# Attention sums laid over a PSUM bank boundary, and input transposes padded to 128 rows, in a kernel of attention and two expert networks

## The chip, the cores and the metric

One Trainium2 chip, one of its cores. The metric is device time in microseconds: 784.9 us is the median of three executions of the kernel before (784.49 to 786.37). A profiled execution of the same kernel is what the rows below come from.

## The reference

Three stages follow each other. The first is attention with a memory, for 2 batches, 8 heads, 576 positions and head size 64; the second and third are dense networks over the 1152 resulting tokens. Only the first is touched by the change.

```python
scores = (q @ k.T) / 8, causal mask, row maximum taken off
a = exp(scores);  a /= a.sum(-1) + 1e-9
local = a @ v
q_p = phi(q)                       # phi(x) = where(x > 0, x, exp(x) - 1) + 1
mem_out = (q_p @ M_prev) / (q_p @ z_prev + 1e-6)
g = 1 / (1 + exp(-beta))
attn = g * mem_out + (1 - g) * local
# second stage: ((x @ w1) * (x @ w2)) @ w3 @ w_out
# third stage: sum over 4 experts of p_e * (relu(x @ w1_e) @ w2_e)
```

## The kernel before

Every matrix product is made in fp32r from operands that are split into a high and a low part (names ending in `_hi` and `_lo`). In the trace ScalarE writes the high part (L469, the helper `copy`), VectorE the rest (L661, the helper `rest`).

The attention stage goes over eight pairs of heads, the steps n = 0 to 7, each with 576 query positions: five blocks of 128, the last of which has 64 rows in use (`QT` = 5, `LAST` = 64, `S` = 576, `HALF` = 288). The two heads of a pair, a = 0 and a = 1, follow each other within a step. The order on every engine is written out by hand; engines meet at semaphores. The order on TensorE within a step, with its lines:

- `transposes(phi3, 4)` (L931): the features phi of the step, five blocks, into PSUM banks 4 and 5. It waits for `phin_made`, which GpSimd gives after it has scaled phi (L426).
- `scores` of head 1 (L950, mask L956), `prob_transposes` of head 0 (L965) and `w_products` (L938, a product of weights needed later) in turn, then `recall(n, 0)` (L977): phi times the memory, the first part of the sum for head 0.
- a wait until the last rest of head 0's probabilities is made, then `k_transposes` and `q_transposes` of the next step (L931, the inputs k into banks 4 and 5, q into banks 0 and 1), and `attend(n, 0)` (L991): probabilities times values, added to the sum.
- `prob_transposes` of head 1 with `scores` of the next step's head 0 and `w_products` in turn, `recall(n, 1)`, two groups of weight transposes (L1007), `attend(n, 1)`.

The head sum lies in PSUM banks 6 and 7, 288 queries in each. `recall` makes 2 x 2 matmuls into it (two halves of the queries, low and high part), `attend` 8 x 2: for key block j only queries from 128 j on count, so the pieces are 288 and 288, 160 and 288, 32 and 288, 192, 64 columns wide. When it is done, ScalarE copies half of the partitions out (`low_rows`, L469, x 576 on 64 partitions) and VectorE adds the other half (`sum_rows`, L753).

Behind the q transposes stands a chain on the other engines: ScalarE copies k (two instructions) and q out of PSUM, VectorE makes their rests (L661 twice, L679), then the last row sums of head 1 (`invert_rowsums`, L731 and L733); GpSimd then scales the last two blocks of head 1's probabilities (`normalize`, L436 twice). `phi_rest` (L691, VectorE, the features of the next step from the freshly loaded q, both inputs in SBUF) stands in VectorE's order behind the first maximum (L740) and the first probability rest of the second half of the step. Then GpSimd makes phi times z (L415), scales v and M (L421, L423); VectorE sums (`phi_norm`, L695 on) and GpSimd scales phi (L426).

At the start VectorE clears a few tiles, among them the unused rows of q (`rows_made`, L664), v (L665), and more (L670 to L675); the first q transposes wait for the tiles of L671 (`zeros_made`).

Of the kernel before, what the change touches and what calls it, by code (L numbers as in the profile page):

```python
# [5 lines left out]
def memory_attention_two_moe_kernel(  # L6
# [35 lines left out]
    P = 128  # L42
    B, H, S, D = q.shape
# [9 lines left out]
    QT = 5  # L53
    LAST = S - 4 * P
    HALF = S // 2
# [21 lines left out]
    with ctx:  # L77
# [30 lines left out]
        phT = [t[:, O_PH:O_PH + S] for t in ht]  # L108
# [54 lines left out]

        def two_banks(b, rows=slice(0, P)):
            return ps[rows, b:b + 2, 0:HALF]

# [298 lines left out]
        def _(act):  # L467
            def copy(dst, src, scale=1.0):
                return act.activation(dst, src, ACT.Copy, scale=scale)  # L469
# [53 lines left out]
            def low_rows(n, a):  # L523
                act.wait_ge(u_done, n * 2 + a + 1)
                o = slice((1 - a) * D, (2 - a) * D)
                copy(low[a * D:(a + 1) * D], two_banks(6, o))\
                    .then_inc(low_copied, 1)

            def output_hi(n, hp, b):
# [128 lines left out]
        def _(dve):  # L658
# [3 lines left out]


            dve.memset(q_sb[LAST:P, 4 * P:], 0.0).then_inc(rows_made, 1)  # L664
            dve.memset(v_sb[:, :], 0.0).then_inc(dve_const, 1)  # L665
            dve.memset(rowsum[:, :], 1.0).then_inc(w_lo, 1)
            for a in range(2):
# [82 lines left out]
            def sum_rows(n, a):  # L750
                dve.wait_ge(low_copied, n * 2 + a + 1)
                r = slice(a * D, (a + 1) * D)
                dve.tensor_tensor(xsum[r, :].rearrange("p (h c) -> p h c", h=2), two_banks(6, r),  # L753
                                  f(low[r]), ALU.add).then_inc(x_summed, 1)

            def output_lo(n, hp, b):
# [168 lines left out]
        def _(pe):  # L925
            PASSES = ((1, 0), (0, 1), (0, 0))

            def transposes(src, b):
                for j in range(QT):
                    w = P if j < 4 else LAST  # L930
                    i = pe.transpose(ps_flat[:, b * 512 + j * P:b * 512 + j * P + w], src[0:w, j, :, :],  # L931
                                     ident[0:w, 0:w])
                return i

            def w_products(f0, f1):
# [33 lines left out]
            def recall(n, a, u_phi):  # L969

                pe.wait_ge(x_summed, 1 + n * 2 + a)
                if a == 0:
                    pe.wait_ge(t_lo, 1 + u_phi + 1)
                    pe.wait_ge(m_lo, n + 1)
                for h in range(2):
                    for x in (1, 0):
                        pe.matmul(ps[:, 6 + h, 0:HALF], mr[a], phT[x][:, h * HALF:(h + 1) * HALF],  # L977
                                  start=x == 1, stop=False)

            def attend(n, a, u0):  # L980

                pe.wait_ge(v_lo, n + 1)
                pe.wait_ge(t_lo, 1 + u0 + QT)
                for j in range(QT):
                    for h in range(2):
                        q0, q1 = max(j * P, h * HALF), (h + 1) * HALF
                        if q0 >= q1:
                            continue
                        for x in (1, 0):
                            last = x == 0 and (j == QT - 1 or (h == 0 and j == 2))  # L990
                            m = pe.matmul(ps[:, 6 + h, q0 - h * HALF:HALF], vr[a][:, j, :], pT[x][:, j, q0:q1],  # L991
                                          start=False, stop=last)
                m.then_inc(u_done, 1)

            def q_transposes(n):
                pe.wait_ge(ld_q, (n + 1) * 64)
                transposes(q3, 0).then_inc(qT_done, 1)
# [83 lines left out]
            pe.wait_ge(ident_made, 2)  # L1081
            pe.wait_ge(identb_made, 1)
            pe.wait_ge(zeros_made, 2)
            q_transposes(0)
            k_transposes(0)
            pe.wait_ge(x_lo, 1)
# [114 lines left out]
```

## Time and profile before

| | us |
|---|---|
| median of the runs | 784.9 |
| lowest and highest run | 784.49, 786.37 |
| span of the profiled execution, first to last instruction | 783.2 |
| TensorE busy (matmuls) | 746.9 |
| weight loads busy | 677.4 |
| VectorE busy | 340.9 |
| ScalarE busy | 272.1 |
| GpSimd busy | 116.9 |

The page gives the span of the profiled execution, not another total; the timed runs lie 1.3 to 3.1 us above that span. The attention stage ends some 235 us after the start; what follows is two dense stages in which TensorE has work nearly all the time. A weight load has a row of its own (engine PEld). Two rows of matmuls overlap, since each row covers an instruction from its start until its results have left the array; so the pace of a stream is read from start to start, not from the durations.

### The profile page before, as it was taken

How to read it: one execution, taken by the hardware profiler on the slowest of the kernel's cores; microseconds unless marked ns; L12 is line 12 of the kernel's file. 1: busy time of each engine (PE TensorE's matmuls, PEld its weight loads, DVE VectorE, ACT ScalarE, POOL GpSimd, SP SyncE). 2: the span in 40 equal slices, each digit the busy share in tenths (PEclk: the TensorE clock that was granted, in tenths of full speed). 3: DMA queues.
4: the chain of work that ended last, by engine and by line, in shares of the span. 5: the costliest groups of instructions: out<-in, count | busy, mean ns of one | idle time of the engine just before them, and what ended most of it. 6: DMA issues, size and time to landing. Idle time of an engine off the chain costs nothing.

```text
span 783.2 us, 11318 instructions
## 1 busy us (share of the span) xinstructions
PE 746.9 (95%) x4184; PEld 677.4 (86%) x4184; DVE 340.9 (44%) x614; ACT 272.1 (35%) x571; POOL 116.9 (15%) x137
## 2 busy tenths in 40 slices
PE   4789899999989999999999999999999999999998
PEld 3678777777779999999999888998889988899886
DVE  6788888878874221222342222422214222152111
ACT  4667767777662221221332201322003220042100
POOL 3255555455530000002000000000000000000000
PEclk9899999999999999999999999999999999999999
DMA  4431232122231000000330110301203002010011
GB/s 132 132 88 40 57 96 68 32 89 67 64 94 41 1 1 1 1 1 4 104 107 1 55 54 0 107 0 38 69 0 107 0 28 79 0 54 0 22 44 54
DMA packets 44171, 37.87 MB, mean 48 GB/s; under 512 B 32752, under 2 KB 33776, under 8 KB 44144
## 3 DMA queue, kind: packets, MB, share of 16 engines
q1 hardware_dynamic: 44144, 37.52, 16.3%
q8 instruction: 16, 0.26, 0.1%
q14 instruction: 11, 0.09, 0.0%
HBM read 35.15 MB, written 2.36 MB: 48 GB/s over the span
## 4 chain that ended last, share of the span: by engine, by line
PE 86%; DVE 5%; issue 3%; ACT 3%; SPq 1%; DMA 1%; DVEq 0%; POOL 0%; ACTq 0%; POOLq 0%
PE ps L1155 26%; PE ps L1166 25%; PE ps L1110 13%; PE ps L1123 6%; PE ps L991 4%; PE ps L950 3%; PE ps L938 3%; PE ps L965 2%; PE ps L931 2%; DVE ht_lo L661 1%; DVE negmax L740 1%; DVE wb_lo L661 1%; PE ps L1007 1%; ACT wb_hi L469 1%; ACT acc L513 1%
## 5 line engine op out<-in xcount | busy, mean ns | idle before, releaser
L639 ACT ACTIVATE ht_hi<-ps 128x384 fp32r<-128x384 f32 x96 | 47.3, 492 | 233.4 <-PE ps L1155 233.4
L1155 PE MATMUL ps<-xt_hi,wa_hi 128*128 128x384 f32 x384 | 128.3, 334 | 0.0
L1155 PE MATMUL ps<-xt_hi,wa_lo 128*128 128x384 f32 x384 | 128.3, 334 | 0.0
L1155 PE MATMUL ps<-xt_lo,wa_hi 128*128 128x384 f32 x384 | 128.3, 334 | 0.0
L1166 PE MATMUL ps<-wb_hi,ht_hi 128*128 128x512 f32 x288 | 112.1, 389 | 0.0
L1166 PE MATMUL ps<-wb_lo,ht_hi 128*128 128x512 f32 x288 | 112.1, 389 | 0.0
L1166 PE MATMUL ps<-wb_hi,ht_lo 128*128 128x512 f32 x288 | 112.0, 389 | 0.0
L901 DVE SCALAR_TENSOR_TENSOR ht_lo<-ps,ht_hi 128x384 fp32r<-128x384 f32 x96 | 53.4, 557 | 121.9 <-ACT ht_hi L639 121.9
L912 DVE SCALAR_TENSOR_TENSOR acc<-ps,dpe,acc 128x512 f32<-128x512 f32 x36 | 27.0, 751 | 154.1 <-PE ps L1166 154.1
L1155 PEld LDWEIGHTS ps<-xt_hi,wa_lo 128*128 128x128 f32 x384 | 72.1, 188 | 0.1
L1155 PEld LDWEIGHTS ps<-xt_lo,wa_hi 128*128 128x128 f32 x384 | 72.1, 188 | 0.1
L1155 PEld LDWEIGHTS ps<-xt_hi,wa_hi 128*128 128x128 f32 x384 | 72.1, 188 | 0.0
L661 DVE TENSOR_TENSOR ht_lo<-ps,ht_hi 128x512 fp32r<-128x512 f32 (+7 forms) x120 | 65.7, 559 | 13.9 <-ACT ht_hi L469 11.9
L469 ACT ACTIVATE ht_hi<-ps 128x512 fp32r<-128x512 f32 (+7 forms) x128 | 62.2, 504 | 23.5 <-PE ps L931 16.3
L436 POOL TENSOR_TENSOR acc<-acc,rowinv 128x128 f32<-128x128 f32 (+4 forms) x80 | 63.2, 818 | 37.1 <-DVE rowinv L733 37.1
L1166 PEld LDWEIGHTS ps<-wb_lo,ht_hi 128*128 128x128 f32 x288 | 54.1, 188 | 11.2
L1166 PEld LDWEIGHTS ps<-wb_hi,ht_hi 128*128 128x128 f32 x288 | 54.1, 188 | 11.2
L1166 PEld LDWEIGHTS ps<-wb_hi,ht_lo 128*128 128x128 f32 x288 | 54.1, 188 | 11.1
L513 ACT ACTIVATE acc<-ps,negmax 128x128 f32<-128x128 f32 (+4 forms) x80 | 45.6, 570 | 42.4 <-DVE negmax L740 42.2
L740 DVE TENSOR_REDUCE negmax<-ps 128x1 f32<-128x128 f32 (+4 forms) x80 | 42.9, 538 | 20.5 <-PE ps L956 19.7
L965 PE MATMUL ps<-ident,acc 128*128 128x128 f32 (+1 forms) x240 | 37.4, 276 | 14.7 <-DVE ht_lo L661 14.3
L965 PEld LDWEIGHTS ps<-ident,acc 128*128 128x128 f32 (+1 forms) x240 | 27.6, 144 | 25.5 <-DVE ht_lo L661 12.3
(130 smaller groups left out, 1303.8 us busy)
## 6 DMA issues: line engine op xcount, KB each, us to landing
stage<-in_moe_w_dram SPq DMA_DIRECT2D x48, 512.0 KB, 3.6
out_dram<-acc SPq DMA_DIRECT2D x9, 256.0 KB, 2.0
q_sb<-in_q_dram SPq DMA_DIRECT2D x16, 128.0 KB, 2.3
k_sb<-in_k_dram SPq DMA_DIRECT2D x16, 128.0 KB, 2.3
v_sb<-in_v_dram SPq DMA_DIRECT2D x16, 128.0 KB, 2.2
stage<-in_moe_w_out_dram SPq DMA_DIRECT2D x3, 512.0 KB, 4.6
z_sb<-in_z_prev_dram SPq DMA_DIRECT2D x8, 64.0 KB, 3.9
acc<-in_moe_w_out_dram SPq DMA_DIRECT2D x1, 512.0 KB, 5.4
```

Source lines behind the costliest of these rows:

```text
L436: pool.tensor_tensor(t, t, rowinv[0:w, 5 * a + i:5 * a + i + 1].to_broadcast([w, min(PW[i], S)]), ALU.mult).then_inc(prob_normed, 1)
L469: return act.activation(dst, src, ACT.Copy, scale=scale)
L513: act.activation(dst, src, ACT.Exp, bias=negmax[0:w, s:s + 1], accum_out=rowsum[0:w, s:s + 1]).then_inc(exp_done, 1)
L639: act.activation(ht[0][:, ff * T + t * NC:ff * T + (t + 1) * NC], ps[:, j % 4, 0:NC], ACT.Relu)\
L661: return dve.tensor_tensor(dst, src, f(hi), ALU.subtract)
L740: dve.tensor_reduce(negmax[0:w, s:s + 1], src, AX.X if i < 4 else AX.XY, ALU.max, negate=True)\
L901: dve.scalar_tensor_tensor(ht[1][:, w], ps[:, j % 4, 0:NC], 0.0, f(ht[0][:, w]), ALU.max, ALU.subtract).then_inc(h_lo, 1)
L965: m = pe.transpose(ps[:, 4 + i % 2, j * w:(j + 1) * w], prob[a][i][0:w, j * P:(j + 1) * P], ident[0:w, 0:w])
L1110: m = pe.matmul(ps[:, bank, 0:NC], w[x][:, c * F + ff * P:c * F + (ff + 1) * P], xt[y][:, c * T + t * NC:c * T + (t + 1) * NC], start=c == ...
L1123: m = pe.matmul(ps[:, 4 + d, 0:NC], w_cmb[x][:, ff * 512 + d * P:ff * 512 + (d + 1) * P], abT[t % 2][y][:, ff * NC:(ff + 1) * NC], start=f ...
L1155: m = pe.matmul(ps[:, j % 4, 0:NC], wa[x][:, c * F + ff * P:c * F + (ff + 1) * P], xt[y][:, c * T + t * NC:c * T + (t + 1) * NC], start=c ...
L1166: m = pe.matmul(ps[:, 4 + m_ % 3, :], ht[x][:, ff * T + m_ * P:ff * T + (m_ + 1) * P], wb[y][:, ff * 512:(ff + 1) * 512], start=ff == 0 an ...
```

## The change

Three edits. The head sum is laid out as one row of 576 columns that begins 128 columns before the end of bank 6, so queries 0 to 127 lie in bank 6 and 128 to 575 in bank 7; `recall` and `attend` cut at query 128, with widths 128 and 448 for `recall` and 128, 448, 448, 320, 192, 64 for `attend`, and the two readers take the same 576 columns through a new view, `attended`. The fifth block of every `transposes` call (q, k and phi) takes 128 rows, not 64. For that, the unused rows of k are cleared once at the start, and TensorE's first wait names that too.

```diff
+        O_U = 6 * 512 + 512 - P
+        def attended(rows):
+            return ps_flat[rows, O_U:O_U + S].rearrange("p (h c) -> p h c", h=2)
...
-                copy(low[a * D:(a + 1) * D], two_banks(6, o))\
+                copy(low[a * D:(a + 1) * D], attended(o))\
...
+            dve.memset(k_sb[LAST:P, 4 * P:], 0.0).then_inc(rows_made, 1)
...
-                dve.tensor_tensor(xsum[r, :].rearrange("p (h c) -> p h c", h=2), two_banks(6, r),
+                dve.tensor_tensor(xsum[r, :].rearrange("p (h c) -> p h c", h=2), attended(r),
...
             def transposes(src, b):
                 for j in range(QT):
-                    w = P if j < 4 else LAST
-                    i = pe.transpose(ps_flat[:, b * 512 + j * P:b * 512 + j * P + w], src[0:w, j, :, :],
-                                     ident[0:w, 0:w])
+                    i = pe.transpose(ps_flat[:, b * 512 + j * P:b * 512 + (j + 1) * P], src[:, j, :, :], ident[:, :])
...
-                for h in range(2):
+                for q0, q1 in ((0, P), (P, S)):
                     for x in (1, 0):
-                        pe.matmul(ps[:, 6 + h, 0:HALF], mr[a], phT[x][:, h * HALF:(h + 1) * HALF],
-                                  start=x == 1, stop=False)
+                        pe.matmul(ps_flat[:, O_U + q0:O_U + q1], mr[a], phT[x][:, q0:q1], start=x == 1, stop=False)
...
                 for j in range(QT):
-                    for h in range(2):
-                        q0, q1 = max(j * P, h * HALF), (h + 1) * HALF
-                        if q0 >= q1:
-                            continue
+                    for q0, q1 in ((0, P), (P, S)) if j == 0 else ((j * P, S),):
                         for x in (1, 0):
-                            last = x == 0 and (j == QT - 1 or (h == 0 and j == 2))
-                            m = pe.matmul(ps[:, 6 + h, q0 - h * HALF:HALF], vr[a][:, j, :], pT[x][:, j, q0:q1],
+                            last = x == 0 and (j == QT - 1 or q0 == 0)
+                            m = pe.matmul(ps_flat[:, O_U + q0:O_U + q1], vr[a][:, j, :], pT[x][:, j, q0:q1],
                                           start=False, stop=last)
...
+            pe.wait_ge(rows_made, 2)
             q_transposes(0)
```

## Rows read from the trace of the kernel before

**Rows 1.** Busy time by stretch: stretch, length, busy (xinstructions) by engine, granted clock, DMA.
```profile
core 0: us, PE busy (x) PEld busy (x) DVE busy (x) ACT busy (x) POOL busy (x), PEclk, DMA share, GB/s
156.10:182.20 26.10, 24.36 (x166) 20.30 (x165) 20.95 (x45) 18.76 (x47) 13.68 (x16) 1.00 0.27 78
235.00:783.00 548.00, 544.42 (x2872) 509.96 (x2871) 154.45 (x235) 109.86 (x190) 3.95 (x1) 1.00 0.11 35
```

**Rows 2.** Waits of the matmuls, 103.4 to 208.6 us (four steps): total, times, longest.
```profile
PE ps L965 <- DVE ht_lo L661: 5.4, 12, 0.6
PE ps L931 <- DVE ht_lo L661: 1.9, 4, 0.5
```

**Rows 3.** Timeline of the weight loads, k and q transposes: start, length, instruction.
```profile
142.70 0.42 PEld L931 LDWEIGHTS ps<-ident,k_sb 128*128 128x128 f32 x4 [0.76 <-issue]
143.29 0.14 PEld L931 LDWEIGHTS ps<-ident,k_sb 64*128 64x128 f32 x1 [0.17 <-issue]
143.49 0.42 PEld L931 LDWEIGHTS ps<-ident,q_sb 128*128 128x128 f32 x4
...
144.28 0.19 PEld L991 LDWEIGHTS ps<-ht_lo,ht_hi 128*128 128x128 f32 x1
```

**Rows 4.** The same view, two other runs of transposes.
```profile
152.28 0.63 PEld L965 LDWEIGHTS ps<-ident,acc 96*128 96x128 f32 x5
...
154.97 0.93 PEld L1007 LDWEIGHTS ps<-ident,stage 128*128 128x128 f32 x8
```

**Rows 5.** Chain of waits, whole span: shares of the 783.2 us by line.
```profile
by line: PE ps L1155 25.5%; PE ps L1166 25.0%; PE ps L1110 12.5%; PE ps L1123 6.4%; PE ps L991 3.5%; PE ps L950 3.5%; issue 3.5%; PE ps L938 3.3%; PE ps L965 2.4%; PE ps L931 2.1%; DVE ht_lo L661 1.5%; DVE negmax L740 1.3%; DVE wb_lo L661 1
```

**Rows 6.** Pieces of that chain in one step: start, length, line.
```profile
170.43 2.08 PE ps L991 x16
...
182.18 1.87 PE ps L991 x16
```

**Rows 7.** Timeline of ScalarE in the same step.
```profile
169.68 0.64 ACT L469 ACTIVATE ht_hi<-ps 64x576 fp32r<-64x576 f32 x1 [0.69 <-PE ps L931]
...
175.49 0.38 ACT L469 ACTIVATE ht_hi<-ps 128x256 fp32r<-128x256 f32 x1
```

**Rows 8.** Timeline of VectorE in the same step.
```profile
171.91 0.76 DVE L679 SCALAR_TENSOR_TENSOR ht_lo<-ps,ht_hi 128x576 fp32r<-128x576 f32 x1
...
174.01 0.29 DVE L740 TENSOR_REDUCE negmax<-ps 128x1 f32<-128x128 f32 x1 [1.07 <-PE ps L956]
...
174.41 1.43 DVE L691 SCALAR_TENSOR_TENSOR acc<-q_sb,acc 128x640 f32<-128x640 f32 x1
...
176.10 0.41 DVE L661 TENSOR_TENSOR ht_lo<-ps,ht_hi 128x256 fp32r<-128x256 f32 x1
...
178.63 0.37 DVE L731 TENSOR_SCALAR rowsum_eps<-rowsum 128x3 f32<-128x3 f32 x1
```

**Rows 9.** Timeline of GpSimd in the same step.
```profile
173.02 2.14 POOL L436 TENSOR_TENSOR acc<-acc,rowinv 128x512 f32<-128x512 f32 x2 [4.40 <-DVE rowinv L733]
...
177.72 1.25 POOL L421 TENSOR_TENSOR v_sb<-v_sb,gate_rest 128x640 f32<-128x640 f32 x1
...
182.45 1.26 POOL L426 TENSOR_TENSOR acc<-acc,norminv 128x640 f32<-128x640 f32 x1 [3.23 <-DVE norminv L700]
```

**Rows 10.** Line L691 over the whole span: shortest, median and longest, in ns.
```profile
L691 DVE SCALAR_TENSOR_TENSOR acc<-q_sb,acc x8: 810/1442/1446, 6.2 to 201.0; 128x640 f32<-128x640 f32 x8
```

**Rows 11.** Timelines of GpSimd and VectorE in the last step.
```profile
222.16 3.12 POOL L436 TENSOR_TENSOR acc<-acc,rowinv 128x512 f32<-128x512 f32 x2 [0.85 <-DVE rowinv L733]
...
222.66 1.62 DVE L661 TENSOR_TENSOR wa_lo<-stage,wa_hi 128x1024 fp32r<-128x1024 f32 x1 [0.58 <-ACT wa_hi L469]
```

**Rows 12.** Timelines of VectorE and GpSimd at the start.
```profile
0.83 0.17 DVE L664 MEMSET q_sb<- 64x128 f32 x1 [0.83 <-PEq L1188]
...
11.47 1.54 POOL L415 TENSOR_TENSOR k_sb<-acc,z_sb 128x640 f32<-128x640 f32 x1 [9.60 <-DMA m_sb<-in_M_prev_dram]
```

**Rows 13.** Timeline of the matmuls near 20 us; busy time by stretch after that.
```profile
20.70 0.83 PE L931 MATMUL ps<-ident,acc 128*128 128x128 f32 x5 [2.69 <-DVE ht_lo L661]
...
22.00:28.80 6.80, 4.28 (x21) 3.83 (x20) 4.28 (x9) 2.46 (x9) 0.00 (x0) 0.50 0.58 139
```

## The prediction

> **What bounds the kernel now.** I read the busy time by stretch first. From 235 us on TensorE is busy 544.42 of 548.00 us, and the change touches nothing there. In an attention step (26.10 us) it is busy 24.36 us [rows 1], so there the waits count. The waits of the matmuls show about 1.35 us a step for L965, which transposes probabilities (three waits), and 0.5 us before the k transposes (L931) [rows 2]. In each step VectorE ends them, so a cut on TensorE is only worth what the chains through VectorE let through. I therefore followed one step, 156 to 184 us, engine by engine.
>
> **Transposes.** Five transposes take 0.79 us from the first weight load to the next group's first (142.70 to 143.49, and 143.49 to 144.28). The 64-row load starts 0.17 us after the four before it have ended, and the load behind it 0.20 us after its own start [rows 3]. Runs without a 64-row block show no such gap: eight of 128 rows start (0.93 - 0.14) / 7 = 0.11 us apart, five of 96 rows 0.12 us apart [rows 4]. So the gap comes with the change of row count from 128 to 64 and back, not with the end of a group, and blocks of 128 rows should run through: five cost 0.50 to 0.55 us. I take 0.53 for each group, a cut of 0.26 (0.24 to 0.29), three groups a step: 0.52 for k and q together, 0.26 for phi. The end of a group moves less than the start of the next, since in an unbroken run a matmul starts one load behind its own: I take 0.10 us for the last k matmul (0.08 to 0.20).
>
> **Pieces of the sum.** The pace of wide matmuls comes from the chain's shares: L1155 is 25.5% of 783.2 us for 1152 matmuls of 384 columns, 0.173 us each; L1166 25.0% for 864 of 512, 0.227 us [rows 5]. That is 0.41 ns a column and 0.014 us a matmul, so 288 columns take 0.134, 320 0.147, 448 0.200 us (bounded by 0.173 and 0.227). Anything under some 230 columns goes at the pace of the loads, 0.11 us [rows 4]. `attend` before: 8 x 0.134 + 8 x 0.11 = 1.95 us; the chain has 2.08 and 1.87 for the two heads [rows 6]. After: 4 x 0.200 + 2 x 0.147 + 6 x 0.11 = 1.75, a cut of 0.19 (0.09 to 0.30). `recall` before 4 x 0.134 = 0.54, after 2 x 0.11 + 2 x 0.200 = 0.62: 0.08 us more (0.03 to 0.14). That of head 0 lies ahead of the 0.5 us wait [rows 2] and costs nothing while that wait lasts.
>
> By the Trainium skill, "TensorE: Matmul & The Clock Gate", Back-to-back issue gap, an isolated matmul costs N / 2.4 + 2.5 ns, so that only columns count; their number is unchanged, and the cut would be 0.01 us instead of 0.19. The 16 matmuls would then take 1.37 us, where the trace has 1.87 to 2.08 [rows 6], so I keep the pace of the loads; by the page the time below would be about 778, an estimate.
>
> **What gets through to the end.** First the pieces ahead of VectorE's L691 (phi). TensorE leaves the k wait at the same time and comes to the next scores 0.52 + 0.19 = 0.71 us earlier; those scores also wait for L679 [rows 8], which hangs on the k copies (first one at 169.68, [rows 7]) and moves by only 0.10, so I take 0.67. VectorE has waited 1.07 us for these scores at 174.01, so its maximum there and L691 behind it move by 0.67: L691 asks at about 173.75 instead of 174.41. GpSimd's two scalings, released by the row sums behind L679, move by 0.10.
>
> Now the point on which most depends. L691 takes 0.81 us alone but 1.42 to 1.45 in seven of eight steps [rows 10]. In the step read here it starts during the second scaling and ends at 175.84; that scaling ends at 173.02 + 2.14 = 175.16, and L691 needs 0.68 more [rows 8, 9]. So it stands still until GpSimd's instruction is over. At its new time it would ask while the first scaling still runs (half of the 2.14 us, 172.92 to 173.97). Rows 11 show what happens then: VectorE's subtraction asks at 222.66 during the first of two scalings, ends at 224.28, and the pair takes 3.12 us instead of 2.14. So VectorE got in between and the second scaling stood back. I expect the same: L691 ends at 173.97 + 0.68 = 174.65, 1.19 us earlier, and the second scaling at about 175.7, well before its transposes near 177.7.
>
> What is late next at L965 (176.56 before) is ScalarE's copy at 175.49, in order behind the exponential that hangs on the same maximum; it moves by 0.67, and VectorE's L661 at 176.10 stood 0.23 us behind its end [rows 7, 8]. So TensorE gets on 0.67 + 0.21 = 0.88 us earlier. Then something is given back: VectorE's L731 (178.63) was held 0.2 us by GpSimd's L421 (177.72, 1.25 us) [rows 8, 9]. L421 comes behind the late second scaling and L415 (1.54 us [rows 12], so it began at about 176.2): the two now begin at 175.7, and L421 moves by only 0.5 us. L731 moves by 0.88, so it is held 0.6. I carry 0.84 for the chain through it to GpSimd's L426, which ends at 183.71 [rows 9], about 0.1 us before phi's transposes could start. TensorE's own work saves another 0.19 - 0.08 = 0.11 there, and together I count 0.94 us at phi's transposes. Their own 0.26 comes on top: ScalarE and VectorE stand idle for them. **Per step 1.20 us.**
>
> Sum: steps 1 to 6 at 1.20 are 7.2; step 0, with weight splitting around it, 0.8; step 7 has no k and q, 0.2. **8.2 us**, against the profiled span from 783.2 to 775.0; the runs lie 1.3 to 3.1 us above the span, and I subtract the same from the median: **776.7 us**. The unknown sizes (448 columns, the gaps, how far L421 holds L731) move a step by 0.2 either way: 775.2 to 778.3.
>
> **Edits at nothing.** The new memset is one more like L664, 0.17 us (up to 0.36 with the gap to the next) [rows 12], ahead of the clearings that release the first q transposes; behind it the start waits 9.60 us for a DMA until 11.47 [rows 12], which covers it; uncovered 0.4 us. TensorE's new wait is on something cleared before what it already waits for, so nothing new queues behind it. The two readers read as many columns. The extra 64 PSUM columns of each fifth block lie in banks that the step's waits already keep free. No DMA is added or moved past another; the next loads only start earlier.
>
> **Rivals.**
> 1. *GpSimd keeps the port* (L691 comes too late for the first scaling, or waits for both). L691 then moves only with GpSimd, 0.10. Per step 0.10 + 0.11 + 0.26 = 0.47; seven steps 3.3, with step 7 3.5: **781.4**. For it: the margin is only about 0.2 us. Against: [rows 11].
> 2. *The change doesn't close the gap* around the fifth block, which would then belong to something other than its rows. Only `recall` and `attend` are left, 0.11 a step: **784.1**. Against: the 96-row run of [rows 4]. By the same page of the Trainium skill, LDWEIGHTS, a load's time hangs on its columns and not on its rows, which by itself would lead here; the loads do read 0.14 us either way, but the gap before them is outside that rule [rows 3].
> 3. *Slower: the clock falls.* With rival 1 the wait at L965 grows from 0.45 to about 1.1 us. TensorE's clock did fall once, to the half level (0.50 granted, 1.2 of 2.4 GHz) for 6.8 us, after waits such as one of 2.69 us [rows 13]. If such a stretch came in every step it would cost half of 6.8 us, 3.4; seven are 24, less 3.5: **805**. It decides where the wait passes what the clock bears; 0.6 us is borne [rows 1, 2].
>
> **How the numbers follow.** Forecast 0.68, rival 1 0.22, rival 2 0.05, rival 3 0.03; 0.02 is left for what I don't see. The range takes the forecast's 775.2 to 778.3 with a little below, and reaches to rival 1 with its own 0.5 us: 774.8 to 782.0. About 0.3% (2.4 us) is what a measurement here can tell from no change. Faster by more: the forecast and most of rival 1, 0.86. Within: 0.10, from rival 2 and the upper part of rival 1. Slower: 0.04.
>
> **What would show it.** Right: no gap before any L931 load, five loads in about 0.55 us; `attend` near 1.75 and `recall` near 0.62 us; L691 near 0.9 us, starting before the second scaling, and that scaling near 1.8 us; steps of about 24.9 us where 26.1 was. Wrong: L691 still at 1.4 us and a longer wait at L965 (rival 1); loads still 0.2 us apart at the fifth block (rival 2); a granted clock of 0.5 past 30 us (rival 3). 448 columns that take much more than 0.2 us would take the gain of `attend`.

## The result, and the profile of the changed kernel

| | before | after |
|---|---|---|
| median of the runs, us | 785.63 (784.49 to 786.76, 4 runs) | 778.02 (776.81 to 780.27, 4 runs) |
| ratio to before, 95% interval | | 0.9888 [0.9863, 0.9913] |
| span of the profiled execution, us | 783.2 | 778.4 |
| first matmul of the dense stages (L1110, after the change L1112), us | 233.3 | 229.0 |

The forecast was 776.7 us (774.8 to 782.0), faster by more than 0.3%. The change made the kernel 7.6 us faster in the medians. Most lines have moved by five to seven, L991 by one: L931 is now L937, L965 is L970, L977 is L982, L991 is L992; on VectorE L661 is L667, L691 is L698, L731 is L738; on GpSimd L415, L421, L426 and L436 are L421, L427, L432 and L442.

Weight loads of the k and q transposes (start, length, instruction), which answer to [rows 3]:

```profile
140.81 0.53 PEld L937 LDWEIGHTS ps<-ident,k_sb 128*128 128x128 f32 x5 [0.76 <-issue]
141.31 0.58 PEld L937 LDWEIGHTS ps<-ident,q_sb 128*128 128x128 f32 x5
141.86 0.19 PEld L992 LDWEIGHTS ps<-ht_lo,ht_hi 128*128 128x128 f32 x1
```

Ten loads now run through in 1.05 us (140.81 to 141.86), where two groups of five took 1.58 us. No load waits inside a group.

Timelines of VectorE and GpSimd in the same step, for [rows 8, 9]:

```profile
145.32 0.29 DVE L747 TENSOR_REDUCE negmax<-ps 128x1 f32<-128x128 f32 x1 [0.44 <-PE ps L961]
145.53 0.28 DVE L667 TENSOR_TENSOR ht_lo<-ps,ht_hi 128x128 fp32r<-128x128 f32 x1
145.73 0.95 DVE L698 SCALAR_TENSOR_TENSOR acc<-q_sb,acc 128x640 f32<-128x640 f32 x1
...
149.78 0.67 DVE L738 TENSOR_SCALAR rowsum_eps<-rowsum 128x3 f32<-128x3 f32 x1
...
144.97 2.72 POOL L442 TENSOR_TENSOR acc<-acc,rowinv 128x512 f32<-128x512 f32 x2 [4.38 <-DVE rowinv L740]
147.65 1.55 POOL L421 TENSOR_TENSOR k_sb<-acc,z_sb 128x640 f32<-128x640 f32 x1
149.18 1.24 POOL L427 TENSOR_TENSOR v_sb<-v_sb,gate_rest 128x640 f32<-128x640 f32 x1
```

L698 asks (its row starts) during the first of the two scalings, lasts 0.95 us instead of 1.43, and the pair of scalings takes 2.72 us instead of 2.14: the second one stood back. That is the handover the prediction took from [rows 11]. From here on *the port* is my name for what such an instruction of VectorE, with two inputs in SBUF, and a scaling of GpSimd cannot have at the same time in these traces.

Pieces of the chain of waits in that step (start, length, line), for [rows 6], and the waits of the matmuls over four steps, 90.8 to 190.8 us, for [rows 2]:

```profile
140.82 1.31 PE ps L937 x10
142.13 1.70 PE ps L992 x12
151.93 0.64 PE ps L982 x4
```

```profile
PE ps L970 <- DVE ht_lo L667: 4.9, 12, 0.6
PE ps L937 <- DVE ht_lo L667: 1.5, 4, 0.4
```

TensorE does less, and it also waits less: 6.4 us in four steps where it was 7.3.

Busy time by stretch (stretch, length, busy time and instructions by engine, granted clock, DMA). The first row is an attention step for [rows 1], the other two have no counterpart in the profile of before:

```profile
153.80:178.85 25.05, 23.47 (x157) 19.67 (x156) 20.63 (x45) 18.61 (x47) 14.25 (x17) 1.00 0.28 81
...
45.60:52.40 6.80, 6.03 (x21) 5.18 (x22) 5.01 (x11) 3.11 (x8) 0.87 (x1) 0.50 0.45 121
223.10:229.90 6.80, 6.46 (x24) 5.70 (x25) 4.32 (x5) 3.77 (x6) 0.00 (x0) 0.50 0.54 199
```

TensorE's clock fell to the half level (0.50 granted, 1.2 of 2.4 GHz) twice more than in the profile of before. So the profiled executions are 4.8 us apart where the medians are 7.6 apart. The four executions of the changed kernel have spans of 775.0, 775.5, 777.0 and 778.4 us at mean granted clocks of 0.996, 0.993, 0.990 and 0.987; the one profiled in detail is the 778.4 one. In the shortest, with the mean clock that the profile of before has (0.996), the span is the forecast's 775.0, 8.2 us below 783.2.

### The profile page after: what moved, and what is told of

The parts are those of the page before. It is cut to its first block, busy times and chain, and to the rows that moved or that the text cites. A ratio compares the mean times of both kernels' runs of the same rounds, so it can differ in the third digit from the quotient of the medians.

```text
span 778.4 us, 11191 instructions
## 1 busy us (share of the span) xinstructions
PE 744.2 (96%) x4120; PEld 678.1 (87%) x4120; DVE 340.0 (44%) x615; ACT 271.0 (35%) x571; POOL 120.5 (15%) x137
## 4 chain that ended last, share of the span: by engine, by line
PE 85%; DVE 5%; ACT 5%; issue 3%; SPq 0%; DMA 0%; ACTq 0%; DVEq 0%
PE ps L1157 26%; PE ps L1168 25%; PE ps L1112 13%; PE ps L1125 6%; PE ps L943 3%; PE ps L992 3%; PE ps L955 3%; PE ps L970 2%; PE ps L937 2%; ACT ht_hi L475 2%; DVE ht_lo L667 2%; ACT ht_lo L475 1%; DVE negmax L747 1%; DVE wb_lo L667 1%; ACT acc L519 1%
## 5 line engine op out<-in xcount | busy, mean ns | idle before, releaser
L667 DVE TENSOR_TENSOR ht_lo<-ps,ht_hi 128x512 fp32r<-128x512 f32 (+7 forms) x120 | 65.8, 560 | 16.4 <-ACT ht_hi L475 14.4
L442 POOL TENSOR_TENSOR acc<-acc,rowinv 128x128 f32<-128x128 f32 (+4 forms) x80 | 67.5, 872 | 35.2 <-DVE rowinv L740 28.9
L519 ACT ACTIVATE acc<-ps,negmax 128x128 f32<-128x128 f32 (+4 forms) x80 | 45.6, 570 | 39.9 <-DVE negmax L747 39.4
L970 PE MATMUL ps<-ident,acc 128*128 128x128 f32 (+1 forms) x240 | 38.2, 280 | 14.1 <-DVE ht_lo L667 14.0
L970 PEld LDWEIGHTS ps<-ident,acc 128*128 128x128 f32 (+1 forms) x240 | 28.4, 147 | 24.9 <-DVE ht_lo L667 11.4
L747 DVE TENSOR_REDUCE negmax<-ps 128x1 f32<-128x128 f32 (+4 forms) x80 | 42.9, 538 | 14.3 <-PE ps L961 13.6
```

The lines of the kernel that those rows point to most:

```text
L442: pool.tensor_tensor(t, t, rowinv[0:w, 5 * a + i:5 * a + i + 1].to_broadcast([w, min(PW[i], S)]), ALU.mult).then_inc(prob_normed, 1)
L519: act.activation(dst, src, ACT.Exp, bias=negmax[0:w, s:s + 1], accum_out=rowsum[0:w, s:s + 1]).then_inc(exp_done, 1)
L667: return dve.tensor_tensor(dst, src, f(hi), ALU.subtract)
L747: dve.tensor_reduce(negmax[0:w, s:s + 1], src, AX.X if i < 4 else AX.XY, ALU.max, negate=True)\
L970: m = pe.transpose(ps[:, 4 + i % 2, j * w:(j + 1) * w], prob[a][i][0:w, j * P:(j + 1) * P], ident[0:w, 0:w])
```

## Where the time went

From the starts of phi's transposes, step by step, in the two profiled executions:

| stretch | before | after | difference | forecast |
|---|---|---|---|---|
| start to phi of step 0 | 20.70 | 20.64 | -0.06 | 0 |
| step 0 | 31.72 | 34.60 | +2.88 | -0.8 |
| steps 1, 3, 5 (sum) | 78.2 | 75.0 | -3.2 | -3.6 |
| steps 2, 4, 6 (sum) | 79.9 | 74.8 | -5.0 | -3.6 |
| step 7 to the first matmul of the dense stages | 22.84 | 23.95 | +1.11 | -0.2 |
| from there to the end | 549.91 | 549.43 | -0.48 | 0 |

The two half-clock stretches lie in step 0 and in step 7, so part of the +2.88 and of the +1.11 is theirs. And inside one step, 3 and 5 on one side, 2, 4 and 6 on the other (start to start; "second wait" is the second wait of L970 in a step, in the transposes of head 0's probabilities; "the waiting L970" is the one behind k, in head 1's):

| stretch | forecast | steps 3, 5 | steps 2, 4, 6 |
|---|---|---|---|
| phi to the second wait | -0.26 | -0.05, -0.09 | -0.29 |
| second wait to k | 0 | -0.01, 0 | -0.45 to -0.50 |
| k to the waiting L970 | -0.88 | -0.89 | -0.89 to -0.90 |
| L970 to the next phi | -0.06 | -0.04, -0.02 | -0.05 to +0.03 |

Step 1, the first pass of the loop over pairs of steps, has -0.29, -0.02, -0.89 and -0.04, so 1.24. The step that the prediction read is step 5; it became 1.00 us shorter (forecast 1.20), its neighbours 1.6 to 1.7 us.

## The experiments

Theory: the padding makes k's scores come earlier, so that VectorE's phi_rest asks before GpSimd's second scaling has begun; it gets the port between the two, and nearly all of the gain in a step comes from that. Rivals: the gain comes from TensorE's own shorter work, or a shift of phi_rest counts only as a shift.

### One part alone

The padding with the sums laid out as before (part of the edit, as against the changed kernel):

```diff
-                for q0, q1 in ((0, P), (P, S)):
+                for h in range(2):
...
-                    for q0, q1 in ((0, P), (P, S)) if j == 0 else ((j * P, S),):
+                    for h in range(2):
+                        q0, q1 = max(j * P, h * HALF), (h + 1) * HALF
```

> The kernel before with the padded transposes alone. Theory (the port is handed over): the scores behind the k and q transposes come 0.5 us earlier, so L691 (phi_rest) asks about 0.1 us before GpSimd's second scaling starts and gets in between; L691 about 0.95 us, k transposes to the waiting L965 transposes about 7.1 us where before has 7.78 and the changed kernel 6.89; 5 to 7 us faster than before. Rival (L691 keeps standing behind both scalings without the 0.2 us of attend): L691 1.4 us, k transposes to L965 about 7.65, 2 us faster than before.

781.0 us (777.9 to 783.7, 6 runs), ratio 0.9932 [0.9906, 0.9957]. VectorE, then GpSimd:

```profile
146.81 0.82 DVE L692 SCALAR_TENSOR_TENSOR acc<-q_sb,acc 128x640 f32<-128x640 f32 x1
...
145.86 2.77 POOL L436 TENSOR_TENSOR acc<-acc,rowinv 128x512 f32<-128x512 f32 x2 [4.38 <-DVE rowinv L734]
```

phi_rest lasts 0.82 us and the second scaling stands back, so the padding is enough for the handover: from k to the waiting L965, which was 7.78 us, it is 7.05 to 7.07. Steps are 25.1 to 25.25 us, 0.18 us longer than with both parts: that is what the layout adds once the port is free, some 1.1 us in all. Where the rest of the 3 us between the two medians lies, these runs don't say: this kernel's profile has the two half-clock stretches too (from 46.1 and 227.0 us), its executions spread over 5.8 us, and the intervals of the two ratios overlap.

The layout with 64-row blocks as before (part of the edit, as against the changed kernel; the clearing of k's rows and TensorE's wait for it go too):

```diff
-                    i = pe.transpose(ps_flat[:, b * 512 + j * P:b * 512 + (j + 1) * P], src[:, j, :, :], ident[:, :])
+                    w = P if j < 4 else LAST
+                    i = pe.transpose(ps_flat[:, b * 512 + j * P:b * 512 + j * P + w], src[0:w, j, :, :],
+                                     ident[0:w, 0:w])
...
```

> The kernel before with the new layout of the head sum alone. Theory: attend takes 1.75 us and recall 0.62, but L691 asks after the second scaling has started, so it stays at 1.4 us and the L965 wait takes the gain: within 1 us of before, k transposes to L965 still 7.75 us or more. Rival (shorter pieces count by themselves): 0.3 us a step, 2 us faster.

786.12 us (12 runs), ratio 0.9996 [0.9981, 1.0010]: no difference. VectorE, then GpSimd:

```profile
148.81 1.61 DVE L697 SCALAR_TENSOR_TENSOR acc<-q_sb,acc 128x640 f32<-128x640 f32 x1
...
147.60 2.14 POOL L442 TENSOR_TENSOR acc<-acc,rowinv 128x512 f32<-128x512 f32 x2 [4.97 <-DVE rowinv L739]
```

TensorE's shorter sum lets phi_rest ask some 0.2 us earlier against the scaling; it stands that much longer (1.61 instead of 1.44 us) and ends at the same time. From k to L970 it is 7.78 us as before. So TensorE's own 0.2 us are worth nothing while GpSimd holds the port, and the two parts do not add up: from k to L970 0.72 us and nothing alone, 0.89 together; 5.0 us and nothing, and 7.6, in the medians.

### How late phi_rest may ask

Clearings of a spare tile on VectorE ahead of phi_rest, in each step, in the changed kernel; first one of 384 columns:

```diff
+            spare = sb("spare", [P, 384], fp32)
...
+                        dve.memset(spare[:, :], 0.0)
```

> The changed kernel with a clearing of 384 columns of a spare tile on VectorE (about 0.4 us, one output in SBUF, no input) ahead of L691 in each step. Theory: L691 now asks after the second scaling has begun, stands behind it again (1.2 to 1.45 us) and ends 1.1 us later than in the changed kernel; L965 0.8 us later per step, 5 to 6 us slower than the changed kernel, about 783. Rival (L691 is not what holds the step): the delay is only 0.4 us and 0.2 of it is hidden; L691 stays at 0.95 us, 1 us slower than the changed kernel, about 779.

780.23 us (778.1 to 782.0, 5 runs), ratio 0.9924 [0.9898, 0.9950]. VectorE, then GpSimd's second scaling by itself:

```profile
146.38 0.38 DVE L822 MEMSET spare<- 128x384 f32 x1
146.67 0.76 DVE L699 SCALAR_TENSOR_TENSOR acc<-q_sb,acc 128x640 f32<-128x640 f32 x1
...
146.50 1.93 POOL L443 TENSOR_TENSOR acc<-acc,rowinv 64x576 f32<-64x576 f32 x1
```

The theory failed: phi_rest still got in, and lasted only 0.76 us; the second scaling, whose row starts 0.17 us ahead of it, stood back for it (the pair took 2.93 us). From k to L970 it is 6.88 us, as in the changed kernel, and the delay costs 0.18 us a step behind L970 (7.49 us to phi where it was 7.31). The rival's outcome, about 779 us, is the nearer one.

I took that for a threshold of some 0.2 us and delayed it further, with four clearings of 128 columns:

```diff
+                        for c in range(4):
+                            dve.memset(spare[:, c * 128:(c + 1) * 128], 0.0)
```

> The kernel after, with four clearings of 128 columns in a spare tile on VectorE ahead of phi_rest (about 0.7 to 0.9 us in each step, where the run with one clearing of 384 columns delayed it by less and phi_rest still got in ahead of GpSimd's second scaling). My theory, made narrower by that run: what decides is whether phi_rest asks before GpSimd's second scaling has taken the port, some 0.2 us after the start of its row. Then here it asks too late, stands until the scaling is over, lasts 1.2 to 1.4 us, and the stretch from the first k transpose to the last L970 wait of the step's middle goes from 6.89 back to 7.6 us or more: 783 to 785 us. The rival, that the place of phi_rest against the scaling doesn't matter and only its delay does: phi_rest stays at 0.8 to 1.0 us, the stretch grows by at most the delay that is not covered (0.2 to 0.4 us), about 780 to 781 us.

782.16 us (781.4 to 782.7, 5 runs), ratio 0.9946 [0.9926, 0.9965]. VectorE, then GpSimd:

```profile
145.66 0.59 DVE L823 MEMSET spare<- 128x128 f32 x4
146.16 1.49 DVE L699 SCALAR_TENSOR_TENSOR acc<-q_sb,acc 128x640 f32<-128x640 f32 x1
...
144.83 2.14 POOL L443 TENSOR_TENSOR acc<-acc,rowinv 128x512 f32<-128x512 f32 x2 [4.38 <-DVE rowinv L741]
```

Now phi_rest stands until the scalings end at 146.97, and the stretch from k to L970 is back at 7.68 us (6.89 in the changed kernel, 7.78 before). Against the run with 384 columns phi_rest asks 0.34 us after the second scaling's start instead of 0.17, and that stretch becomes 0.8 us longer for a clearing that is some 0.2 us longer: more than the delay counts. It also says what the handover is worth: of the 0.89 us between k and L970, 0.79 go when phi_rest is held, some 4.7 us in six steps. The median lies 0.8 us under the expected range, which left out that the gains outside this stretch stay: steps are 25.7 to 25.9 us, where before had 26.1 and 26.6.

Two more runs tell whether the delay alone sets the point. The first has one clearing of 512 columns, the second three of 128:

```diff
+        spare = sb("spare", [P, 512], fp32)
...
+                        dve.memset(spare[:, :], 0.0)
```

> The kernel after, with one clearing of 512 columns in a spare tile ahead of phi_rest, where one of 384 columns let phi_rest begin 0.17 us after the start of GpSimd's second scaling and still get in, and four of 128 (0.34 us after that start) did not. Theory: what decides is the delay alone, with the point between 0.17 and 0.34 us; here phi_rest begins about 0.3 us after the scaling's start, is held and lasts about 1.5 us, and the stretch from k to L970 is 7.6 us or more. The rival, that a long clearing still running when the first scaling ends keeps the port for VectorE: phi_rest lasts 0.75 to 0.8 us as with 384 columns, the second scaling about 2.05 us, and the stretch is 6.9 to 7.0 us.

```profile
148.06 0.48 DVE L822 MEMSET spare<- 128x512 f32 x1
148.46 0.76 DVE L699 SCALAR_TENSOR_TENSOR acc<-q_sb,acc 128x640 f32<-128x640 f32 x1
...
147.16 3.07 POOL L443 TENSOR_TENSOR acc<-acc,rowinv 128x512 f32<-128x512 f32 x2 [4.39 <-DVE rowinv L741]
```

```diff
+                        for c in range(3):
+                            dve.memset(spare[:, c * 128:(c + 1) * 128], 0.0)
```

> The kernel after, with three clearings of 128 columns ahead of phi_rest, so that it begins about 0.20 us after the start of the second scaling, near the 0.17 us at which it got in behind one clearing of 384 columns. Theory of the delay alone: near the point between the two, either way, with the same outcome as the other run's point allows (got in if the point lies above 0.20, else held, 1.5 us). The rival, that a long clearing keeps the port: phi_rest is held here, lasts about 1.6 us, and the stretch from k to L970 is 7.6 to 7.8 us, although it asks hardly later than behind the 384 columns.

```profile
145.65 0.45 DVE L823 MEMSET spare<- 128x128 f32 x3
146.01 1.63 DVE L699 SCALAR_TENSOR_TENSOR acc<-q_sb,acc 128x640 f32<-128x640 f32 x1
...
144.82 2.14 POOL L443 TENSOR_TENSOR acc<-acc,rowinv 128x512 f32<-128x512 f32 x2 [4.39 <-DVE rowinv L741]
```

One run of each, 782.19 us both, with other numbers of half-clock stretches; the rows decide. Behind one clearing of 512 columns phi_rest asks 0.31 us after the second scaling's start and gets in (k to L970 6.92 us); behind three of 128 it asks 0.19 us after it, is held, and lasts 1.63 us (7.68 us). So the delay alone doesn't decide, and my threshold falls. Behind a long clearing that runs when the first scaling ends, GpSimd stood back until phi_rest had had its turn (the pair of scalings is 0.93 us longer). Behind short clearings, one of which also runs across that moment, it didn't.

That the length is the cause is not shown. The instruction directly ahead of phi_rest had begun before the second scaling's row where phi_rest got in late (by 0.12 and 0.09 us), and after it where it was held (by 0.11 us behind three clearings, 0.26 behind four); no run separates this from the length. Nor does it take a clearing: in step 0 a rest of a weight block stands directly behind VectorE's `sum_rows` (0.74 us), which had begun before GpSimd's scaling of v in all four kernels named next. The rest got in where it asked 0.37 us (kernel before) and 0.21 us (layout alone) after the start of that scaling's row, and was held where it asked 0.16 us (padding alone) and 0.02 us (changed kernel) after it. What decides once GpSimd's row has begun is open.

### The rest of the chain

The copy of the head sum (`low_rows`) behind the first probabilities of head 1 instead of ahead of them, on ScalarE, in the changed kernel:

```diff
+                    if i == 1:
+                        low_rows(n, 0)
...
-                    if i == 0:
-                        low_rows(n, 0)
...
```

> The changed kernel with two of ScalarE's steps swapped: the copy of the head sum (low_rows of head 0, 0.65 us) stands behind the copy of the second block of probabilities instead of ahead of it (in step 0 one weight split moves behind it too). Theory: in the changed kernel the wait of L965 hangs on that copy of probabilities; 0.27 us a step goes, 2 us in all, about 776. Rival: VectorE's maximum behind L691 is as late, and no more than 0.05 us a step goes, 777.5 to 778.

779.52 us (777.4 to 780.1, 6 runs), ratio 0.9918 [0.9900, 0.9937]: no gain over the changed kernel, so the theory's 776 us failed, and the median lies above the rival's range too. The stretch from k to L970 fell by 0.31 us, to 6.58, and that from L970 to phi rose by 0.28, to 7.59. VectorE and GpSimd, and then TensorE's waits from 145.2 to 153.0 us, within that stretch:

```profile
147.20 0.99 DVE L738 TENSOR_SCALAR rowsum_eps<-rowsum 128x3 f32<-128x3 f32 x1
...
146.92 1.25 POOL L427 TENSOR_TENSOR v_sb<-v_sb,gate_rest 128x640 f32<-128x640 f32 x1
```

```profile
PE ps L937 <- POOL acc L432: 0.2, 1, 0.2
```

The gain goes into VectorE's row sums, which GpSimd's scaling of v holds for 0.8 us (0.99 instead of 0.16 alone); behind them come `phi_norm`, GpSimd's scaling of phi, and a wait that phi's transposes did not have.

The scalings of v and M moved behind the next `normalize` on GpSimd, in the changed kernel:

```diff
+                pool.wait_ge(norminv_made, n + 1)
+                pool.tensor_tensor(phi.rearrange("p (g d) -> p g d", d=D), phi.rearrange("p (g d) -> p g d", d=D),
...
+            def scale_values(hp, n):
...
-                pool.wait_ge(norminv_made, n + 1)
-                pool.tensor_tensor(phi.rearrange("p (g d) -> p g d", d=D), phi.rearrange("p (g d) -> p g d", d=D),
...
+                    scale_values(hp + b, n + 1)
...
```

> The kernel after, with GpSimd's scalings of v (L427) and M (L429) moved behind normalize of the next step's head 0; GpSimd's order between phi times z, the scaling of phi and the two normalizations stays. My theory: rowsum_eps (L738), which L427 holds at 0.67 us, falls to 0.2 us, and the stretch from L970 to phi's transposes goes from 7.31 to about 7.24 us, some 0.1 us a step, 0.5 us in all. In step 0 the rest of the weights (L667, 128x1024) no longer meets the scaling of v and takes 1.2 us instead of 2.30; the wait of L943 for it, 1.39 us, goes. If the fall of the clock at 45.6 us hangs on that wait, it goes too, and step 0 is 2 to 3 us shorter than in the kernel after (30.2): 775 to 776 us. The rival, that the clock falls for other reasons than this wait: the half-clock stretch near 45 us stays, and the time is 777 to 778 us.

778.88 us (777.3 to 781.1, 6 runs), ratio 0.9908 [0.9888, 0.9928]. `rowsum_eps` falls from 0.67 to 0.16 us as expected, but the stretch from L970 to phi stays at 7.31 us: TensorE has no wait in it, so its own matmuls set it, and the hold of 0.5 us had been covered. In step 0 the wait for `wb_lo` goes from 1.40 to 0.3 us, and yet the clock fell there, for 3.4 us (47.6 to 51.0 us at 0.50) where the changed kernel's profile has 6.8. From k to k step 0 is 2.3 us shorter (27.94 where it was 30.23), but the k transposes that begin this stretch come 2.1 us later (37.75 and 35.66 us): 0.8 us of that lie ahead of phi's first transposes, and from there a rest of a weight block stands 2.98 us instead of 1.77. The next k transposes are only 0.19 us earlier, so little of the 2.3 us is a gain. The theory is wrong in its gain in a step; the rival is right that the half-clock stretch stays, though the median lies 0.9 us above its range; and the fall can't be laid to that wait. This kernel's profile has a second half-clock stretch from 225.1 us on.

Both edits, that of the copy and that of the scalings, together:

> The scalings of v and M moved as in the run before, and the copy of the head sum (low_rows) put behind the probabilities, which alone made the stretch up to L970 0.31 us shorter and gave it back 0.28 us later. My theory is that it was given back because L427 held rowsum_eps: with L427 moved away, the 0.3 us stay, the step goes from 24.9 to about 24.55 us, and with the extra half-clock stretches gone the time is 774.5 to 776 us. The rival, that it was given back to the row sums or the copies and not to L427: steps of 24.8 us, and no more than 0.5 us below the run with the scalings moved alone.

775.82 us (775.6 to 778.5, 5 runs), ratio 0.9877 [0.9855, 0.9898]. Waits of the matmuls over four steps, 88.8 to 187.6 us:

```profile
PE ps L974 <- DVE ht_lo L671: 3.8, 8, 0.6
PE ps L941 <- DVE ht_lo L671: 1.9, 5, 0.4
```

From k to L970 6.58 us, from L970 to phi 7.31: now the 0.31 us stay, and steps are 24.62 to 24.8 us from k to k (24.93 to 25.08 in the changed kernel). So it was L427 that gave them back. Six times 0.3 us is 1.8; the median lies 2.2 us below the changed kernel's, and this profile also has no half-clock stretch past 30.3 us.

The same with GpSimd's waits for v and M behind phi times z (in `prepare`; part of the edit, as against the changed kernel):

```diff
-                pool.wait_ge(ld_v, (n + 1) * 64)
-                pool.wait_ge(ld_m, (n + 1) * 16)
                 pool.tensor_tensor(zphi[:, :].rearrange("p (j c) -> p j c", j=QT),
...
+                pool.wait_ge(ld_v, (n + 1) * 64)
+                pool.wait_ge(ld_m, (n + 1) * 16)
                 pool.wait_ge(norminv_made, n + 1)
```

> The run before, and GpSimd's waits for the loads of v and M put behind phi times z, so that at the start phi times z waits for z alone. Theory: the start's chain through phi was released by the load of M (9.60 us of waiting until 11.47); it now begins when z is there and the first phi transposes come up to 1.5 us earlier: 773 to 775 us. The rival, that the first step waits for the other loads or the weights anyway: the same time as the run before, within 0.5 us.

775.39 us (774.6 to 777.3, 5 runs), ratio 0.9873 [0.9852, 0.9893]. phi's first transposes start at 19.86 instead of 21.34 us, but 0.07 us a step is lost between L970 and phi. The span is 1.0 us less in the profiled executions, the median 0.4 us: too little for these runs to tell from none. Both versions lie below the changed kernel in their medians, by 2.2 and 2.6 us; each was timed against its own runs of before, and the intervals overlap with that of the changed kernel, so the order of the three is likely and not settled.

## Why the prediction was right, point by point

**Transposes: right.** A group of five was to take 0.53 us and takes 0.50 to 0.55; no gap before a load. So the gap did belong to the 64-row block, and rival 2 falls. The last k matmul was to come 0.10 us earlier against the first and comes 0.09. By the Trainium skill, "TensorEngine Tiling (Array Packing)", Key Properties, a change of the tiling mode drains the array; the traces agree as far as they go, with a gap of 0.17 and 0.20 us on the two sides of 64 rows [rows 3] and none beside 96 [rows 4].

**Pieces of the sum: right for head 0, too much for head 1.** From first start to the next group `attend` of head 0 goes from 1.98 to 1.79 us, the cut of 0.19 that was forecast; that of head 1 goes from 1.95 to 1.82 (153.20 to 155.02), a cut of 0.13. `recall` goes from 0.52 to 0.64 (forecast 0.62). 448 columns do go at 0.20 us, but the first of them in each group takes 0.26. So past L970, where head 1's sum lies, TensorE's own saving is 0.01 to 0.02 us by these lengths and 0.02 to 0.05 in five of six steps of the table, not 0.11. The layout alone made no difference (0.9996).

**The port: right, and the largest part of the result.** k to L970 was to become 0.88 us shorter and became 0.89. Against k, phi_rest comes 0.71 us earlier (forecast 0.67) and the scalings 0.09 (0.10); phi_rest was to last near 0.9 us (0.95), the second scaling near 1.8 (1.72). The runs with one part alone and with clearings show that the gain of this stretch hangs on phi_rest getting in: without the padding, and behind three or four short clearings, it is held (1.49 to 1.63 us) and at most 0.10 us is left. My theory that nearly all of a step's gain comes from this holds for steps 3 and 5 (0.89 of 1.00); in steps 2, 4 and 6 it is about half. Rival 1 is what the run with four short clearings shows, at 782.2 us where its price was 781.4.

**What is given back at `rowsum_eps`: not on the path.** L738 was held for 0.5 us, as forecast (0.6), but TensorE has no wait behind it; taking the hold away moved nothing (7.31 us both times). It comes onto the path only when L970 moves another 0.3 us.

**phi's own 0.26 us: right in steps 1, 2, 4 and 6, wrong in 3 and 5.** The prediction put it whole on the path, "ScalarE and VectorE stand idle for them". In the step read, the chain of waits after the change goes through VectorE's sequencer:

```profile
155.85 0.05 DVE rowinv L740
155.90 0.03 issue
155.93 0.07 DVEq L852
156.00 0.24 issue
156.24 0.09 DVEq L852
156.32 0.05 issue
156.38 0.30 DVE negmax L747
```

L852 is the head of VectorE's loop over pairs of steps. The first maximum (L747) waits for its jump back, 0.45 us from 155.93 to 156.38, and not for TensorE's scores: the last row of those, L961 at 155.91, takes 0.23 us and was over at 156.14. Step 3 has the same rows of L852 (105.93 to 106.40 us). In steps 2, 4 and 6, whose chain has no such row, and in step 1, the 0.29 us stay.

**Steps 2, 4, 6: a gain that I had not seen.** I read one step and took it for all. Steps k to k of before were 26.08 and 26.6 us by turns. In the longer ones VectorE's two small subtractions in `m_sb` met GpSimd's scaling; VectorE, then GpSimd, in step 4 of the kernel before and of the one after:

```profile
140.33 0.95 DVE L661 TENSOR_TENSOR ht_hi<-m_sb,ht_hi 64x64 fp32r<-64x64 f32 x2
...
140.22 1.76 POOL L436 TENSOR_TENSOR acc<-acc,rowinv 128x128 f32<-128x128 f32 x3
```

```profile
138.75 0.55 DVE L667 TENSOR_TENSOR ht_hi<-m_sb,ht_hi 64x64 fp32r<-64x64 f32 x2
...
138.78 1.80 POOL L442 TENSOR_TENSOR acc<-acc,rowinv 128x128 f32<-128x128 f32 x3
```

Before, they asked 0.11 us after the scaling had begun; after, 0.03 us ahead of it, and they last 0.55 instead of 0.95 us. In steps 4 and 6 that is most of the 0.45 us. In step 2 they last 0.77 us before, which is 0.22 of the 0.50; the other 0.28 are an idle stretch of VectorE ahead of them, for which the profile names no cause. No run tried this by itself, but it does not hang on phi_rest: the same 0.45 to 0.50 us are gone in every run with the padding, also where four clearings hold phi_rest, and not with the layout alone. It more than makes up for the 0.17 to 0.21 us missing from steps 3 and 5: six steps were forecast at 7.2 us and gave 8.3.

**Step 0: wrong.** Forecast -0.8 us, measured +2.9 in the profiled execution, with a half-clock stretch in it. VectorE's rest of a weight block meets GpSimd's scaling of v. VectorE, GpSimd and TensorE, before and after:

```profile
44.13 0.74 DVE L753 TENSOR_TENSOR xsum<-ps,ht_lo 64x576 f32<-64x576 f32 x1
44.79 1.21 DVE L661 TENSOR_TENSOR wb_lo<-stage,wb_hi 128x1024 fp32r<-128x1024 f32 x1
...
44.42 2.69 POOL L421 TENSOR_TENSOR v_sb<-v_sb,gate_rest 128x640 f32<-128x640 f32 x1
...
46.05 0.50 PE L938 MATMUL ps<-wb_hi,ht_lo 128*128 128x512 f32 x1 [0.30 <-DVE wb_lo L661]
```

```profile
43.35 0.74 DVE L760 TENSOR_TENSOR xsum<-ps,ht_lo 64x576 f32<-64x576 f32 x1
44.01 2.30 DVE L667 TENSOR_TENSOR wb_lo<-stage,wb_hi 128x1024 fp32r<-128x1024 f32 x1
...
43.99 1.24 POOL L427 TENSOR_TENSOR v_sb<-v_sb,gate_rest 128x640 f32<-128x640 f32 x1
...
46.37 0.79 PE L943 MATMUL ps<-wb_hi,ht_lo 128*128 128x512 f32 x1 [1.40 <-DVE wb_lo L667]
```

Before, the rest held the port, although it asked 0.37 us after the scaling's row had begun, and the scaling stood for 2.69 us, which nobody waited for. After, it asks 0.02 us after that start, the scaling has the port, and TensorE waits 1.40 us for the rest. Its wait there was 0.3 us before, so the port that gives time in the other steps takes 1.1 us here. The prediction followed a step in the middle and gave step 0 a share of it; it did not follow step 0's own order. Without the 3.4 us between the spans of 778.4 and 775.0, steps 0 and 7 together would be some 0.6 us longer than before (2.9 and 1.1 less 3.4, an estimate), where 1.0 us less was forecast.

**The clock: partly rival 3's sign, by another way.** The granted clock was 0.50 past 30 us, as that rival's sign says, but at two places, and not from a longer wait at L965: that wait became shorter. At half the clock, 6.8 us do the work of 3.4, so two stretches cost up to 6.8 us, less what waits cover; the spans of 775.0 and 778.4 us of the same kernel say 3.4 us for the pair, if the execution of 775.0 us had neither; of that one only the mean clock is known, and its 0.996 leaves room for one stretch of 6.8 us, as in the profile of before. A wait of 1.30 us stands ahead of the first stretch, and one of 1.40 us (until 46.37) is under way when it begins at 45.6; 1.11 and 0.49 us stand ahead of the second (223.1 us). But 2.7 us at the same place (the run with the copy moved) went without a fall, and so did 1.31 us in the profile of before; with 1.30 and 0.3 us it fell (the run with v and M moved). Executions of the kernel before also differ in this: eight of twelve lie at 782.8 to 784.6 us with 0.996 or more, four at 786.0 to 786.4 with 0.991. What decides whether the clock falls in a given execution is open.

**The sum.** Forecast 8.2 us. The six steps gave 1.1 us more than their term, step 0 and the last step lost theirs, and the half-clock stretches took up to 3.4 us more in some executions. The median, 778.0, lies 1.3 us above the forecast; the execution without the extra stretches has the forecast's span. That it fits so closely is in part luck, since the misses in steps 2, 4 and 6 and in step 0 have opposite signs.

## What to carry to other kernels

Ask for each VectorE instruction with two SBUF inputs which GpSimd instruction runs when it starts: moving phi_rest 0.17 us towards the boundary between two GpSimd instructions (layout alone) was worth nothing, and 0.43 us, across it (padding alone), 0.72 us a step. Read each kind of step, the first, the odd and the even ones, before one of them is multiplied. And a transpose with an unused half of its rows was cheaper here padded to 128 rows than cut to 64 (0.50 to 0.55 us instead of 0.79 for five blocks, of which one was cut).

## What the runs showed of the hardware that I had not expected

- An instruction of VectorE that waited for the port got it at the boundary between two GpSimd instructions that were queued back to back, and the second one stood for its whole length (1.72 to 1.77 us instead of 1.14). By the Trainium skill, "SBUF — State Buffer", Who interferes with whom, whoever issues first holds the shared pair for the whole instruction. The traces agree (phi_rest asks 0.23 us ahead of the second scaling's row and goes first), and add that the row of a GpSimd instruction can begin before it holds the port (by 0.17 us and more, next point).
- A clearing of 384 or 512 columns on VectorE, which reads nothing from SBUF, was followed by phi_rest ahead of a GpSimd instruction whose row had begun 0.17 and 0.31 us earlier, while behind clearings of 128 columns 0.19 us was too late. Behind `sum_rows`, which reads one input from SBUF, 0.21 and 0.37 us were in time, and 0.02 and 0.16 us were not. The same section says that a VectorE instruction with at most one SBUF input, outside its two-port modes, does not contend with GpSimd; either it does here, or something else kept GpSimd back; the rows don't tell which.
- The jump back of VectorE's loop takes 0.45 us in the chain of waits (155.93 to 156.38), and is on the path once TensorE comes early enough.
- The granted clock differed between executions of one kernel: the changed kernel's spans of 775.0 to 778.4 us go with mean clocks of 0.996 to 0.987. Two half-clock stretches of 6.8 us more make that difference in the mean (2 x 6.8 x 0.5 of 778 us is 0.009), so they are likely what the 3.4 us between the two spans are.
